# Moving the split of w_v from GpSimd to ScalarE and VectorE, and the last divisions of attention to later stages

## The edit

ScalarE makes the high parts of w_v's four pieces and VectorE their low parts, among the squares of block 0 (behind tiles 1, 2, 5 and 6); GpSimd made both. In the last step of attention, VectorE makes the last row maxima without divisions between them. Pair 6's divisions come in and behind block 0's mixed tokens, and pair 7's among the squares of block 1 instead of block 0. Waits on the cut pieces are renumbered.

```diff
@@ -196,7 +196,7 @@
     scores_ready = sem("scores_ready"); probs_ready = sem("probs_ready"); head_ready = sem("head_ready")
     head_kept = sem("head_kept"); recip_done = sem("recip_done"); x_ready = sem("x_ready")
     stage_in = [sem(f"stage_in{i}") for i in range(2)]
-    w_hi = sem("w_hi"); w_lo_pool = sem("w_lo_pool"); w_lo_dve = sem("w_lo_dve")
+    w_hi = sem("w_hi"); wv_hi = sem("wv_hi"); w_lo_pool = sem("w_lo_pool"); w_lo_dve = sem("w_lo_dve")
     shift_done = sem("shift_done"); mixed_done = sem("mixed_done"); mixh_done = sem("mixh_done")
     mixl_done = sem("mixl_done")
     k_ready = sem("k_ready"); relu_done = sem("relu_done"); square_done = sem("square_done")
@@ -347,12 +347,12 @@
             sp.wait_ge(w_lo_pool, n - 1)
             load_piece(n)
         for n in range(N_W1, N_C2):
-            if n - 2 < N_WV:
+            if n - 2 < N_W1:
                 sp.wait_ge(w_lo_pool, n - 1)
             elif n - 2 < N_C1:
-                sp.wait_ge(w_lo_dve, n - 1 - N_WV)
+                sp.wait_ge(w_lo_dve, n - 1 - N_W1)
             else:
-                sp.wait_ge(w_lo_pool, N_WV + n - 1 - N_C1)
+                sp.wait_ge(w_lo_pool, N_W1 + n - 1 - N_C1)
             load_piece(n)
 
         def store(j):
@@ -485,8 +485,8 @@
             _, hi, lo = pieces[n]
             pool.wait_ge(stage_in[n % 2], landed(n))
             high(hi, staged(n, hi)).then_inc(w_hi, 1)
-            if n < N_WV or n >= N_C1:
-                pool.wait_ge(w_hi, n + 1)
+            if n < N_W1 or n >= N_C1:
+                pool.wait_ge(w_hi, n + 1 if n < N_W1 else n + 1 - (N_WV - N_W1))
                 pool.tensor_tensor(lo, staged(n, lo), f32(hi), ALU.subtract).then_inc(w_lo_pool, 1)
 
         key_parts(0, 0, 0)
@@ -501,9 +501,6 @@
             step(2 * it + 1, 0, it + 1, True)
         step(PAIRS - 2, 1, PAIRS // 2 - 1, False)
         for n in range(N_W1):
-            cut(n)
-        pool.wait_ge(head_ready, 2 * PAIRS)
-        for n in range(N_W1, N_WV):
             cut(n)
         pool.wait_ge(z_ready, NBLK * PPB)
         pool.wait_ge(mixl_done, NBLK * MIX)
@@ -652,10 +649,19 @@
             act.wait_ge(x2_done, GIVEN + PPB * j)
             act.activation(gate[:, n, :], ps_x[:, n % 2, 0:HALF], ACT.Sigmoid).then_inc(gate_done, 1)
 
+        def wv_high(n):
+            _, hi, _ = pieces[n]
+            if n == N_W1:
+                act.wait_ge(head_ready, 2 * PAIRS)
+            act.wait_ge(stage_in[n % 2], landed(n))
+            act.activation(hi, staged(n, hi), ACT.Copy).then_inc(wv_hi, 1)
+
         def channel(j, more):
             for f in range(NF1 + 1):
                 if f < NF1:
                     relu_k(j, f)
+                if isinstance(j, int) and j == 0 and f in WV_HIGH_AT:
+                    wv_high(N_W1 + WV_HIGH_AT.index(f))
                 if f > 0:
                     square_high(j, f - 1)
             if more:
@@ -677,6 +683,7 @@
                 if n + 2 < PPB:
                     gate_tile(j, n + 2)
 
+        WV_HIGH_AT = (1, 2, 5, 6)
         channel(0, True)
         with act.Fori(1, NBLK - 1) as j:
             channel(j, True)
@@ -950,7 +957,7 @@
                 mm.then_inc(z_ready, 1)
 
         def channel_out(j):
-            pe.wait_ge(w_lo_pool, N_WV)
+            pe.wait_ge(w_lo_dve, N_WV - N_W1)
             pe.wait_ge(head_kept, HEAD_GIVEN + 8 * PAIRS)
             for o in range(PPB):
                 pe.wait_ge(x2_done, GIVEN + PPB * j + max(0, o - 1))
@@ -978,7 +985,7 @@
                 mm.then_inc(t_ready, 1)
 
         def token_up(b):
-            pe.wait_ge(w_lo_dve, N_TOK - N_WV)
+            pe.wait_ge(w_lo_dve, N_TOK - N_W1)
             for t in range(NFT):
                 if b == 0:
                     pe.wait_ge(gate_done, GIVEN + NBLK * PPB)
@@ -1037,7 +1044,7 @@
                     mm = passes(ps_s[:, f % 4, 0:HALF], c1h[:, t, w], c1l[:, t, w], uh[:, t, :], ul[:, t, :],
                                 t == 0, t == PPB - 1)
                 mm.then_inc(c_ready, 1)
-            pe.wait_ge(w_lo_pool, N_WV + N_C2 - N_C1)
+            pe.wait_ge(w_lo_pool, N_W1 + N_C2 - N_C1)
             for o in range(PPB):
                 pe.wait_ge(result_done, GIVEN + PPB * j + max(0, o - 1))
                 for f in range(NF2):
@@ -1048,7 +1055,7 @@
                                 f == 0, f == NF2 - 1)
                 mm.then_inc(y_ready, 1)
 
-        pe.wait_ge(w_lo_dve, N_C1 - N_WV)
+        pe.wait_ge(w_lo_dve, N_C1 - N_W1)
         with pe.Fori(0, NBLK) as j:
             channels(j)
 
@@ -1252,11 +1259,11 @@
 
         for n in range(OWN):
             half_maximum(PAIRS - 1, UNITS - OWN + n)
-            if n >= 2:
-                divide(PAIRS - 2, 0, n - 2)
         maximum(PAIRS - 1, 1)
         dve.wait_ge(x_ready, X_GIVEN + PPB)
-        mix(0, lambda n: divide(PAIRS - 2, 0, 3 + n) if n < 3 else None)
+        mix(0, lambda n: divide(PAIRS - 2, 0, n - 5) if n >= 5 else None)
+        divide(PAIRS - 2, 0, MIX - 4)
+        divide(PAIRS - 2, 0, MIX - 3)
 
 
         def square_tile(j, f):
@@ -1276,7 +1283,9 @@
                     square_tile(j, f)
                 if f > 0:
                     square_low(j, f - 1)
-                if isinstance(j, int) and j == 0 and f < KC:
+                if isinstance(j, int) and j == 0 and f - 1 in WV_LOW_AT:
+                    wv_low(N_W1 + WV_LOW_AT.index(f - 1))
+                if isinstance(j, int) and j == 1 and f < KC:
                     divide(PAIRS - 1, 1, f)
 
         def block_end(j):
@@ -1293,12 +1302,21 @@
         def cut_low(n):
 
             _, hi, lo = pieces[n]
-            dve.wait_ge(w_hi, n + 1)
+            dve.wait_ge(w_hi, n + 1 - (N_WV - N_W1))
             dve.tensor_tensor(lo, staged(n, lo), f32(hi), ALU.subtract).then_inc(w_lo_dve, 1)
 
+        def wv_low(n):
+
+            _, hi, lo = pieces[n]
+            dve.wait_ge(wv_hi, n + 1 - N_W1)
+            dve.tensor_tensor(lo, staged(n, lo), f32(hi), ALU.subtract).then_inc(w_lo_dve, 1)
+
+        WV_LOW_AT = (1, 2, 5, 6)
         squares(0)
         block_end(0)
-        with dve.Fori(1, NBLK - 1) as j:
+        squares(1)
+        block_end(1)
+        with dve.Fori(2, NBLK - 1) as j:
             squares(j)
             block_end(j)
```

## The program it belongs to

```python
# attention: B, H, S, D = 2, 8, 768, 64; 16 clusters
mask = q_assign[:, :, :, None] == k_assign[:, :, None, :]
scores = np.where(mask, scale * (q @ k.T), -1e9)
attn = np.exp(scores - max(scores)); attn = attn / (sum(attn) + 1e-9)
x = attn @ v                                   # (2, 768, 512)
# channel layer, d_ff = 1024
xk = mu_k * x + (1.0 - mu_k) * x_prev          # x_prev: x shifted by one token
xr = mu_r * x + (1.0 - mu_r) * x_prev
k = np.maximum(xk @ w_k, 0.0)
x = (1.0 / (1.0 + np.exp(-(xr @ w_r)))) * (k * k @ w_v)
# mixer, d_tok = 256, d_ch = 1536
u = x + (np.maximum(x.T @ w_tok1, 0.0) @ w_tok2).T
out = u + np.maximum(u @ w_ch1, 0.0) @ w_ch2
```

## Baseline

| what | value |
|---|---|
| time, median of 3 (lowest, highest) | 720.79 us (720.73, 721.61) |
| the profiled execution: time, span | 719.03 us, 717.2 us |
| mean granted clock of TensorE | 0.971 |
| TensorE busy | 685.8 us, 96% |
| VectorE busy | 393.1 us, 55% |
| ScalarE busy | 303.4 us, 42% |
| GpSimd busy | 260.0 us, 36% |
| the chain that ended last | TensorE 84%, VectorE 9%, ScalarE 3% |

### One profiled run, no edit

One profiled execution on the slowest core, in us unless ns is written; L12 is line 12 of the kernel. 1 busy time (PEld: TensorE's weight loads), 2 busy tenths in 40 slices (PEclk: granted clock), 3 DMA queues, 4 the chain that ended last, 5 costly groups with the idle time before them and its releaser, 6 DMA issues.

```text
span 717.2 us, 10867 instructions
## 1 busy us (share of the span) xinstructions
PE 685.8 (96%) x3739; PEld 627.7 (88%) x3739; DVE 393.1 (55%) x674; ACT 303.4 (42%) x641; POOL 260.0 (36%) x217
## 2 busy tenths in 40 slices
PE   7799999999999997978999999999999999999998
PEld 5577888878787775878999999998999999999998
DVE  5857788797979789695253453556522131130210
ACT  2357767776877865736161543303021130120210
POOL 6767777777877787340000000139100000000000
PEclk7589999999999999997999999999999999999999
DMA  7001010202010004040000000053000000000000
GB/s 223 16 30 45 23 52 17 67 0 67 17 50 0 23 1 146 30 118 0 1 0 0 0 0 1 24 198 131 1 1 23 22 0 22 22 0 33 11 11 33
DMA packets 23231, 26.16 MB, mean 36 GB/s; under 512 B 13984, under 2 KB 16800, under 8 KB 23200
## 3 DMA queue, kind: packets, MB, share of 16 engines
q1 hardware_dynamic: 23200, 25.76, 11.3%
HBM read 22.61 MB, written 3.15 MB: 36 GB/s over the span
## 4 chain that ended last, share of the span: by engine, by line
PE 84%; DVE 9%; ACT 3%; issue 2%; DMA 1%; POOLq 0%; ACTq 0%; SPq 0%; DVEq 0%
PE ps_v L818 9%; PE ps_s L926 8%; PE ps_s L927 8%; PE ps_s L928 8%; PE ps_v L926 8%; PE ps_v L927 8%; PE ps_v L928 8%; PE ps_s L793 5%; PE ps_x L767 4%; PE ps_s L794 4%; PE ps_s L730 2%; PE ps_v L811 2%; PE ps_v L813 2%; PE ps_v L812 2%; PE ps_x L926 2%
## 5 line engine op out<-in xcount | busy, mean ns | idle before, releaser
L1151 DVE TENSOR_REDUCE halfmax<-ps_x 128x1 f32<-128x384 f32 x186 | 100.6, 552 | 39.6 <-PE ps_x L767 38.0
L767 PE MATMUL ps_x<-k,q 128*128 128x384 f32 (+1 forms) x186 | 90.2, 491 | 2.1 <-POOL q L379 1.1
L463 POOL TENSOR_TENSOR plo<-whole,phi 128x768 fp32r<-128x768 f32 x42 | 79.3, 1889 | 32.7 <-ACT phi L561 28.9
L818 PE MATMUL ps_v<-probs,vones 128*128 128x384 f32 x216 | 88.8, 501 | 0.9 <-ACT sums L574 0.6
L706 ACT ACTIVATE h2h<-ps_s 128x384 fp32r<-128x384 f32 x48 | 23.6, 492 | 155.2 <-PE ps_s L928 155.2
L793 PE MATMUL ps_s<-q,k 128*128 128x384 f32 x192 | 71.9, 375 | 6.2 <-ACT q L550 4.2
L1332 DVE SCALAR_TENSOR_TENSOR h2l<-ps_s,h2h 128x384 fp32r<-128x384 f32 x48 | 26.8, 558 | 74.6 <-ACT h2h L706 74.6
L794 PE MATMUL ps_s<-q,k 97*128 97x384 f32 (+1 forms) x192 | 65.6, 342 | 0.0
L928 PE MATMUL ps_v<-h2h,c2l 128*128 128x384 f32 x192 | 64.1, 334 | 0.0
L926 PE MATMUL ps_s<-uh,c1h 128*128 128x384 f32 x192 | 64.1, 334 | 0.0
L927 PE MATMUL ps_s<-ul,c1h 128*128 128x384 f32 x192 | 64.1, 334 | 0.0
(11 more groups left out here) (173 smaller groups left out, 1766.2 us busy)
## 6 DMA issues: line engine op xcount, KB each, us to landing
stage<-in_w_ch SPq DMA_DIRECT2D x8, 768.0 KB, 4.4
qraw<-in_q_t SPq DMA_DIRECT2D x8, 384.0 KB, 3.3
kraw<-in_k_t SPq DMA_DIRECT2D x8, 384.0 KB, 4.0
vones<-in_v SPq DMA_DIRECT2D x16, 192.0 KB, 2.9
out_t<-result SPq DMA_DIRECT2D x16, 192.0 KB, 1.9
stage<-in_w_k SPq DMA_DIRECT2D x4, 512.0 KB, 3.6
stage<-in_w_v SPq DMA_DIRECT2D x4, 512.0 KB, 3.4
stage<-in_w_tok SPq DMA_DIRECT2D x2, 768.0 KB, 4.7
```

What stands on the lines that cost most here:

```text
L463: pool.tensor_tensor(plo[k % 2][:, :], whole[k % 2][:, :], f32(phi[k % 2][:, :]), ALU.subtract).then_inc(plo_done, 1)
L767: pe.matmul(rough_bank(q, n), q1[i][h][r, t * P:(t + 1) * P], k1[i][h][r, half * HALF:(half + 1) * HALF], start=True, stop=True).then_inc( ...
L818: mm = pe.matmul(dst, vones[i][h][:, c, :], probs[n % 2][:, cols], start=(c == first), stop=(c == last))
L1151: dve.tensor_reduce(halfmax[:, n // 2, n % 2:n % 2 + 1], rough_bank(q, n), AX.X, ALU.max).then_inc(halfmax_ready, 1)
```

## Timing with the edit

The kernel now needs 1.5% less time.

| what | before | changed |
|---|---|---|
| median of 4 runs (lowest, highest) | 721.04 us (720.73, 721.61) | 709.70 us (708.52, 712.22) |
| ratio, 95% interval | | 0.9846 (0.9817 to 0.9876) |
| the profiled execution: time, span | 719.03, 717.2 us | 710.45, 708.7 us |
| TensorE busy | 685.8 us, 96% | 685.5 us, 97% |
| VectorE, ScalarE, GpSimd busy | 393.1, 303.4, 260.0 us | 390.6, 307.2, 245.3 us |

TensorE's busy time is the same within 0.3 us in both profiles, so nearly all of the gain is in what it waits.

What follows compares the result with a forecast made beforehand. The prediction took TensorE (96% busy) to bound the kernel, so only its waits could be won. Its sum was 720.8 - 8.9 (block 0) - 1.5 (end of attention) + 0.5 (late squares) = 710.9 us, range 708.0 to 714.5.

Steps and rivals of the forecast that it cites:

- GpSimd's work slows VectorE's operations with two inputs: Block 0: a VectorE subtract of 384 columns takes 2.76 us while GpSimd subtracts w_v's lows, 0.55 us with GpSimd silent.
- The costs of the moved work: Block 0: four subtracts and four copies of 1024 columns, at most 1.5 us each, 6 us on either engine, would fit.
- The term of 8.9 us in block 0: First gate of block 0: 7.4 us of wait plus 2.5 us of slowed clock, less 1.0 us of wait left.
- 1.0 us of wait: TensorE's wait for block 0's first gate, forecast to shrink from 7.4 us to 1.0 us.
- the shifts and the table load of 1.28 us: Before block 0's first gate: two shifts and a table load, still to come along with the last square.
- the way to a slower kernel: Block 0: w_v's third and fourth piece land late, the 7.4 us wait returns and grows; about 723 us, slower 0.03.
- No drop of the clock: Behind block 0's first-gate wait: the granted clock, before 0.53 for 5.4 us, costing about 2.5 us, would not fall.
- The end of attention: Row maxima no longer wait for divisions; multiply-adds still meet GpSimd's w1 subtracts; 1.5 us less.
- the wait for the maxima that I counted: End of attention: TensorE's 1.60 us before the last row maxima's transposes goes.
- The 0.5 us charged for the late start of the squares: Block 0: pair 6's six divisions start the squares some 3 us late; slack absorbs most, 0.5 us charged.
- Block 1 was to carry pair 7's divisions: Block 1 can carry the last pair's divisions: a tile with one takes 2.1 us, its products too.

## Looking back

### Why the prediction was right

The main cause of the 11.3 us (10.5 us when measured again) is that a wait on TensorE nearly ended. Before, its third gate product of block 0 stood 7.4 us for ScalarE's first gate, since VectorE's squares were late; with the change it stands 2.0 us. Those 5.4 us, 0.9 to 2.5 us of slowed clock behind the wait, and 2.2 us at the end of attention sum to 8.5 and 10.1 us; two profiles of the changed kernel are shorter by 8.2 and 10.0 us. Two things had made the squares late, and each is shown by itself. Moving only the divisions brought the wait to 4.4 us and the kernel to 715.2 us; giving only w_v to ScalarE and VectorE brought it to 3.8 us and the kernel to 717.2 us, both against 720.4 us. When six unrelated subtracts were put on GpSimd in the changed kernel, the wait was 8.0 us and the time 717.9 us against 709.7 us; part of that is that w_v's third and fourth piece then landed later too (ScalarE stood 2.6 us for them instead of 1.0 us).

I predicted 710.9 us, from 8.9 us less in block 0, 1.5 us less at the end of attention, and 0.5 us more for squares that start late. Point by point:

- That GpSimd's work slows VectorE's operations with two inputs was right: 2.76 us for a subtract of 384 columns beside GpSimd, 0.55 us without, and 2.2 us again beside the unrelated subtracts, while reciprocals, with one input, took 0.94 us throughout. The Trainium skill, "SBUF — State Buffer", section "Who interferes with whom", has it that VectorE and GpSimd share one pair of ports, held for a whole instruction by the one that has it, and that VectorE's operations with both inputs in SBUF contend with GpSimd's instructions that read SBUF. With these numbers the trace agrees.
- The costs of the moved work were bounds, 1.5 us for a piece on either engine. They measured 1.06 us on ScalarE and 1.22 us on VectorE.
- The term of 8.9 us in block 0 was too large. I left 1.0 us of wait; it is 2.0 us. I saw the shifts and the table load of 1.28 us, but not that the third piece lands 1.0 us after ScalarE wants it (its load waits for the first low part to free the staging buffer and runs from 304.7 to 308.8 us), nor that a low part of 1.22 us stands ahead of the last square. With the third and fourth piece behind the squares the wait was 0.4 us, which shows that the two together made it. I had these late pieces as the way to a slower kernel, and they were real, at 1 us instead of the whole wait.
- "No drop of the clock" held in one profiled execution and not in another: behind the same 2.0 us of wait the granted clock was 0.52 for 3.3 us in the first, and 1.00 in the second. Block 0 gave 6.3 us in the first and 7.8 us in the second. Which of the two an execution gets stays open.
- The end of attention gave 2.2 us instead of 1.5 us. TensorE's waits there sum to 1.60 + 0.83 + 0.58 + 0.63 = 3.6 us before and 1.00 + 0.39 + 0.23 = 1.6 us with the change. The first is the wait for the maxima that I counted, and I let most of what followed stand. Of the later ones, that for `q` grew from 0.83 to 1.00 us, and those for exponentials and kept sums fell from 1.21 to 0.62 us. With the divisions moved alone the stretch was shorter by the same 2.2 us, and with only w_v moved by nothing, so the divisions are the cause; that the later waits shrank because the multiply-adds no longer queue behind divisions is read from the timeline, not tested.
- The 0.5 us charged for the late start of the squares was not spent. They start 3.0 us behind the first relu (300.09 against 297.10 us), as I said, but with the last two pieces out of the way the wait at the gate was 0.4 us in spite of it.
- Block 1 was to carry pair 7's divisions, and it did: no wait of TensorE stands there.

So the path, the cause and the range were right, but that the sum comes so near is partly luck: the gain in block 0 was put 1.1 to 2.6 us too high, and against that stand 0.7 us too little at the end of attention and a charge of 0.5 us that wasn't spent. The profiles give 8.2 us (with the fallen clock) and 10.0 us, my sum was 9.9 us. The first median's 11.3 us lies above both; with an interval of 8.9 to 13.2 us, and a stretch ahead of the change that took 258.1 to 260.1 us from profile to profile, I read nothing into the rest.

### What to carry to other kernels

An engine that is only 55% busy can still be the one that TensorE waits for: read the stage, and there the length of the same operation with and without GpSimd beside it. Work taken from GpSimd may cost its new engine less than it cost by being beside it: four pieces cost VectorE 4.9 us, while the five operations on squares that ran beside GpSimd had taken 1.4 to 2.8 us each, 1.9 us on average, instead of 0.55 us. Work that is put among the links of a chain can delay the chain's last link, as one low part of 1.22 us did here. Putting it behind the chain did not pay here either, since the next stage began with the same engine and a new wait of 1.2 us stood there.

### What the runs showed of the hardware

Behind a wait of 2.0 us TensorE's granted clock fell from 1.00 to about 0.5, that is from its level of 2.4 GHz to that of 1.2 GHz, in one execution, and stayed at 1.00 in another of the same kernel. It fell only 1.4 us after work had come back (317.7 to 319.1 us), and TensorE was busy throughout these 1.4 us. Behind 258 us, waits of 1.0 to 1.6 us were never followed by a fall in the eight profiles; the four of 3.8, 4.4, 7.4 and 8.0 us, one in a profile each, came with one each time.

VectorE's multiply-add of three operands is held up by GpSimd too: two of 384 columns took 5.25 us (3.5 and 1.8 us) beside GpSimd at the end of attention in the changed kernel, and 0.62 us each elsewhere. ("Three operands" are two tiles and one number per partition.) Each ended 0.4 us behind an instruction of GpSimd:

```profile
274.17 3.46 POOL L490 TENSOR_TENSOR w1l<-stage,w1h 128x1536 fp32r<-128x1536 f32 x1
274.52 5.25 DVE L1185 SCALAR_TENSOR_TENSOR mixed<-xt,mu,shifted 128x384 f32<-128x384 f32 x2 [1.20 <-ACT shifted L575]
277.60 1.78 POOL L379 TENSOR_SCALAR w1h<-stage 128x1536 fp32r<-128x1536 f32 x1
```

GpSimd's rounding copies have one input, and here the second of the two ended only behind such a copy (277.60 + 1.78 = 279.4 us, the multiply-adds at 279.8 us). In the kernel before, a subtract of 384 columns that began at 305.29 us, beside such a copy (304.93 to 306.28 us), took 1.39 us and ended 0.4 us behind the copy, long before GpSimd's next subtract did (308.9 us). So the copies hold VectorE up as well as the subtracts.

A memset, which only writes, did not. It came ahead of the six unrelated subtracts, and a division's multiply of 128 columns beside it took 0.29 us, against 1.0 us beside the subtracts:

```profile
296.96 1.39 POOL L508 MEMSET t1h<- 128x1536 f32 x1 [11.81 <-PE ps_v L833]
297.91 0.29 DVE L1184 TENSOR_TENSOR xt<-xt,sums 128x128 f32<-128x128 f32 x1
```

This is a single case.
